# The second gate's weights are folded into the first mixture's down weights: ten extra columns in each down product

## The edit

For each expert the program now multiplies the down weights with the second gate and skip matrix (ten columns, the last one zero) on the chip. This is done in the filter stage: a transposed copy of the down weights comes in as two halves per expert, one expert per batch, and the products are kept in SBUF (`ahead`). When an expert opens in the first mixture, its ten columns are split into high and low and laid in front of each 256 columns of the down weights, so that each down product has 266 columns; after scaling, the rows carry the ten logits, and `choose_next` reads them there. The scaled copy `res`, its transposes, their copies and the gate products of the first mixture are gone. `kept` holds only the four columns behind the 256 of a row in the first mixture. `choose_next` moves from behind the sixth `h_lo` to behind the second, `weigh_next` from behind the hidden products to behind the fifth `h_lo`. The second mixture's computation stays as it was.

```diff
+L = E + 2
+            "ahead": sb("ahead", [128, E, NF, L]),
 # filter stage, SyncE
+            def load_turned(b, h):
+                if past(b, 1) or h > 0:
+                    sp.wait_ge(ahead_done, 2 * b + h)
+                src = w2_t[b_at(b), :, h * (F // 2):(h + 1) * (F // 2)].rearrange("o (c p) f -> p (o c) f", c=2)
+                sp.dma_start(turned[:], src).then_inc(turned_in, 16)
...
             with sp.Fori(1, B - 2) as c:
+                load_turned(c, 0)
                 move(c + 1, c)
+                load_turned(c, 1)
                 load_x(c + 2)
 # filter stage, ScalarE
+            def copy_ahead(b, h):
+                act.wait_ge(ahead_done, 2 * b + h + 1)
+                fs = slice(h * NF // 2, (h + 1) * NF // 2)
+                nc.scalar.activation(k["ahead"][:, b_at(b), fs].rearrange("p o f l -> p (o f) l"), p_ahead[:, fs],
+                                     ACT.Copy).then_inc(ahead_copied, 1)
...
                 copy_a(b + 1)
+                copy_ahead(b, 0)
                 copy_t(b)
+                copy_ahead(b, 1)
 # filter stage, TensorE
+            def look_ahead(b, h):
+                pe.wait_ge(turned_in, 32 * b + 16 * h + 16)
...
+                for f in range(h * NF // 2, (h + 1) * NF // 2):
+                    at = (f % (NF // 2)) * 128
+                    for c in range(2):
+                        mm = nc.tensor.matmul(p_ahead[:, f], turned[:, c, at:at + 128], wg2[:, c],
+                                              start=(c == 0), stop=(c == 1))
+                mm.then_inc(ahead_done, 1)
...
                 stage_a(b + 1)
+                look_ahead(b, 0)
                 stage_d(b, GP * b + 2 * GP)
+                look_ahead(b, 1)
 # mixture stage
-    L = E + 1
+    DX = D + L if first else D
+    Y = DX - D
+        K0 = D if first else 0
+        kept = sb("kept", [128, NB, ROW - K0])
-            res = sb("res", [128, NB, D])
-            res_t = sb("res_t", [128, 2, 2, 128])
 # ScalarE
+                    if first:
+                        e = field(act, table, s, EXPERT, E - 1)
+                        nc.scalar.activation(down_hi_w[:, :, 0:Y], k["ahead"][:, bass.ds(e, 1)].rearrange(
+                            "p o f l -> p (o f) l"), ACT.Copy)
-                for n in range(NB if first else 1):
-                    act.wait_ge(o_done, NB * s + n + 1)
-                    if first:
-                        if n == 0:
-                            act.wait_ge(x_kept, s + 1)
-                        nc.scalar.activation(res[:, n], p_o[n % 2][:, 0:D], ACT.Copy,
-                                             scale=kept[:, n, GATE:GATE + 1]).then_inc(res_copied, 1)
-                    if n == 0:
-                        copy_x(s + 1)
-                    if first and 1 <= n < NB - 1:
-                        copy_gt(s, n - 1)
+                act.wait_ge(o_done, NB * s + 1)
+                copy_x(s + 1)
 # VectorE
-                    if first:
-                        dve.wait_ge(res_copied, NB * s)
-                nc.vector.tensor_copy(kept, xin).then_inc(x_kept, 1)
+                nc.vector.tensor_copy(kept, xin[:, :, K0:]).then_inc(x_kept, 1)
-                dve.wait_ge(logits_done, NB * s + NB)
+                dve.wait_ge(rows_copied, NB * s + NB)
+                seen = rows[:, bass.ds(par, 1), :, 0:L].rearrange("p a n l -> p (a n) l")
+                if opening and first:
+                    e = field(dve, table, s, EXPERT, E - 1)
+                    dve.wait_ge(down_hi, NF * kord + 1)
+                    nc.vector.tensor_tensor(down_lo_w[:, :, 0:Y], k["ahead"][:, bass.ds(e, 1)].rearrange(
+                        "p o f l -> p (o f) l"), down_hi_w[:, :, 0:Y].bitcast(F32), ALU.subtract)
-                    if before is not None and f == 5:
-                        choose_next(before)
+                    if before is not None and f == 1:
+                        choose_next(before, (s + 1) & 1)
+                    if before is not None and f == 4:
+                        weigh_next(before, (s + 1) & 1)
-                    if first:
-                        dve.wait_ge(res_copied, NB * s + n + 1)
-                        ins = nc.vector.tensor_scalar(to, p_o[n % 2][:, 0:D], gate, None, ALU.mult)
+                        ins = nc.vector.tensor_scalar(to, p_o[n % 2][:, 0:DX], gate, None, ALU.mult)
 # TensorE
-                        mm = nc.tensor.matmul(p_o[n % 2][:, 0:D], h[:, f, tok], w[:, at],
+                        mm = nc.tensor.matmul(p_o[n % 2][:, 0:DX], h[:, f, tok], w[:, f],
-            def transpose_res(s, n):
-            def gate_logits(s, n):
...
-            def hidden(s, width, before):
+            def hidden(s, width):
                 for f in range(NF):
                     up(s, f, width)
-                    if before is not None and f == 0:
-                        transpose_res(before, NB - 2)
-                    if before is not None and f == 1:
-                        gate_logits(before, NB - 3)
-                        transpose_res(before, NB - 1)
-                    if before is not None and f == 2:
-                        gate_logits(before, NB - 2)
-                    if before is not None and f == 3:
-                        gate_logits(before, NB - 1)
```

More of the change, by code:

```diff
@@ L325, in filter_stage @@
         p_l_end = p_c[1][:, 0:G * E].rearrange("p (g e) -> p g e", e=E)
-        p_p = ps("p_p", [128, 512])[:, 0:2 * G * E].rearrange("p (a g e) -> p a g e", a=2, e=E)
+        p_p_bank = ps("p_p", [128, 512])
+        p_p = p_p_bank[:, 0:2 * G * E].rearrange("p (a g e) -> p a g e", a=2, e=E)
+        p_ahead = p_p_bank[:, 2 * G * E:2 * G * E + NF * L].rearrange("p (f l) -> p f l", l=L)
         consts_in, ma_in = sem("consts_in"), sem("ma_in")
+        wg2_in, turned_in = sem("wg2_in"), sem("turned_in")
+        ahead_done, ahead_copied = sem("ahead_done"), sem("ahead_copied")
         tables_in = [sem(f"tables_in{i}") for i in range(len(U_CHUNKS))]
@@ L417, in _ @@
             load_x(1)
+            sp.wait_ge(set_up, 5)
+            sp.dma_start(wg2[:, :, 0:E], w_gate2.rearrange("(c p) e -> p c e", c=2)).then_inc(wg2_in, 16)
+            for c in range(2):
+                sp.dma_start(wg2[:, c, E:E + 1], w_skip2[c * 128:(c + 1) * 128]).then_inc(wg2_in, 16)
+            load_turned(0, 0)
             move(1, 0)
+            load_turned(0, 1)
             load_x(2)
             with sp.Fori(1, B - 2) as c:
+                load_turned(c, 0)
                 move(c + 1, c)
+                load_turned(c, 1)
                 load_x(c + 2)
+            load_turned(B - 2, 0)
             move(B - 1, B - 2)
+            load_turned(B - 2, 1)
             sp.wait_ge(a_done, GP * B)
+            for h in range(2):
+                load_turned(B - 1, h)
             load_weights(sp, k, w1, w2, 0, k["first_raw"][0])
@@ L504, in _ @@
             copy_a(1)
+            copy_ahead(0, 0)
             copy_t(0)
+            copy_ahead(0, 1)
             with act.Fori(1, B - 1) as b:
@@ L508, in _ @@
                 copy_a(b + 1)
+                copy_ahead(b, 0)
                 copy_t(b)
+                copy_ahead(b, 1)
             copy_c(B - 1, B - 2)
+            for h in range(2):
+                copy_ahead(B - 1, h)
             copy_t(B - 1, last=True)
@@ L723, in ranks @@
                 pe.wait_ge(chosen, t + 1)
+                if lo == 0:
+                    pe.wait_ge(ahead_copied, 2 * t + 2)
                 if lo > 0:
@@ L730, in ranks @@
                                  start=True, stop=True).then_inc(ranks_done, 1)
+            def look_ahead(b, h):
+                pe.wait_ge(turned_in, 32 * b + 16 * h + 16)
+                if past(b, 1) and h == 0:
+                    pe.wait_ge(placed, b)
+                if past(b, 1) or h > 0:
+                    pe.wait_ge(ahead_copied, 2 * b + h)
+                for f in range(h * NF // 2, (h + 1) * NF // 2):
+                    at = (f % (NF // 2)) * 128
+                    for c in range(2):
+                        mm = nc.tensor.matmul(p_ahead[:, f], turned[:, c, at:at + 128], wg2[:, c],
+                                              start=(c == 0), stop=(c == 1))
+                mm.then_inc(ahead_done, 1)
             pe.wait_ge(ma_in, 16)
@@ L736, in _ @@
             pe.wait_ge(consts_in, 16 * 6)
-            pe.wait_ge(set_up, 4)
+            pe.wait_ge(set_up, 5)
+            pe.wait_ge(wg2_in, 48)
+            look_ahead(0, 0)
             stage_d(0, 2 * GP)
+            look_ahead(0, 1)
             with pe.Fori(1, B - 1) as b:
@@ L741, in _ @@
                 stage_a(b + 1)
+                look_ahead(b, 0)
                 stage_d(b, GP * b + 2 * GP)
+                look_ahead(b, 1)
             stage_bc(B - 1, B - 2)
+            for h in range(2):
+                look_ahead(B - 1, h)
             stage_d(B - 1, B * GP, last=True)
@@ L897, in mixture_stage @@
         w_raw = k["stage"][:, 0:WALL]
```

(90 more changed lines are left out.)

49 lines of the change are left out of this document (16 added, 33 removed).

## What the kernel has to compute

```python
# x: (8, 2496, 256); the filter is a circular convolution along the sequence, by FFT
x = irfft(rfft(x, axis=1) * (filt_r + 1j * filt_i), n=2496, axis=1).reshape(19968, 256)

# first mixture: 8 experts, D = 256, F = 1024, every token goes to its best expert
logits = x @ moe_w_gate
e = argmax(logits); gate = softmax(logits)[e]
x = gate * (relu(x @ moe_w1[e]) @ moe_w2[e])

# second mixture: only tokens with a positive skip score are computed
do = x @ moe2_w_skip > 0
logits = x[do] @ moe2_w_gate
e = argmax(logits); gate = softmax(logits)[e]
out = x.copy()
out[do] = x[do] + gate * (relu(x[do] @ moe2_w1[e]) @ moe2_w2[e])
```

## Baseline

| what | before |
|---|---|
| median of 3 runs | 2416.59 us (2415.11 to 2424.74) |
| profiled execution, its own time / span | 2409.77 us / 2408.0 us |
| TensorE busy, share of the span | 2136.0 us, 89% |
| VectorE / ScalarE / GpSimd busy | 1132.3 / 744.3 / 608.1 us |
| TensorE busy in 250 to 350 us (filter stage) | 94.8 of 100 us |
| TensorE busy in 1200 to 1400 us (first mixture) | 193.1 of 200 us |
| granted clock in 1200 to 1400 us | 0.99 |
| wait of TensorE before the inverse products (line 689), 200 to 650 us | 21.3 us |
| DMA busy share in 250 to 350 us / 1200 to 1400 us | 0.78 / 0.18 |

### Profiler output for the unedited kernel

How to read it: one execution, slowest core, us unless ns; L and a number is a source line. 1 busy time by engine, 2 the same in 40 slices (tenths; PEclk the granted TensorE clock), 3 DMA queues, 4 the chain that set the end, 5 groups by cost and what they waited for, 6 DMA issues and landing times. The chain is left out here.

```text
span 2408.0 us, 45919 instructions
## 1 busy us (share of the span) xinstructions
PE 2136.0 (89%) x13061; PEld 1795.7 (75%) x13062; DVE 1132.3 (47%) x2902; ACT 744.3 (31%) x1398; POOL 608.1 (25%) x629
## 2 busy tenths in 40 slices
PE   5999999999639999998999999999899089999996
PEld 2567666676429888888888889888888078889885
DVE  1245433444434554555545555455554246554553
ACT  1222232222113333333333343333433024332331
POOL 0031233311521332222332222332223102111111
PEclk7999999999859999999999999999899589999998
DMA  8866787777421211211112121211112023232311
GB/s 238 240 190 182 223 216 210 198 186 205 118 71 42 67 56 48 79 37 60 52 52 70 46 70 43 67 58 46 45 32 84 15 80 107 86 98 87 100 45 45
DMA packets 171122, 240.25 MB, mean 100 GB/s; under 512 B 21099, under 2 KB 141632, under 8 KB 170479
## 3 DMA queue, kind: packets, MB, share of 16 engines
q1 hardware_dynamic: 119471, 166.73, 24.1%
q0 software_dynamic: 29760, 50.81, 6.8%
q10 hardware_dynamic: 21632, 20.45, 3.0%
HBM read 137.75 MB, written 126.64 MB: 110 GB/s over the span
## 5 line engine op out<-in xcount | busy, mean ns | idle before, releaser
L1333 PE MATMUL mix_p_o<-mix_w_hi,mix_h_hi 128*128 128x256 f32 x1855 | 538.1, 290 | 14.1 <-DVE mix_rows L1264 6.5
L1333 PE MATMUL mix_p_o<-mix_w_lo,mix_h_hi 128*128 128x256 f32 x1832 | 517.1, 282 | 0.0
L1333 PE MATMUL mix_p_o<-mix_w_hi,mix_h_lo 128*128 128x256 f32 x1832 | 515.9, 282 | 0.0
L1047 POOL DMA_INDIRECT region<-mix_rows,mix_next_idx x168 | 164.2, 977 | 824.4 <-DVE mix_rows L1262 774.7
L1051 POOL DMA_INDIRECT out<-mix_rows,mix_out_idx x252 | 246.4, 978 | 476.0 <-DVE mix_rows L1264 402.8
L1333 PEld LDWEIGHTS mix_p_o<-mix_w_hi,mix_h_hi 128*128 128x128 f32 x1855 | 350.6, 189 | 21.0 <-issue 8.7
L1333 PEld LDWEIGHTS mix_p_o<-mix_w_hi,mix_h_lo 128*128 128x128 f32 x1832 | 346.1, 189 | 2.4
L1333 PEld LDWEIGHTS mix_p_o<-mix_w_lo,mix_h_hi 128*128 128x128 f32 x1832 | 345.2, 188 | 0.0
L444 POOL DMA_INDIRECT region<-rows,idx x192 | 192.2, 1001 | 485.2 <-issue 485.2
L1108 ACT ACTIVATE mix_h_hi<-mix_p_h 128x512 fp32r<-128x512 f32 x252 | 150.6, 598 | 368.0 <-PE mix_p_h L1312 366.4
L1312 PE MATMUL mix_p_h<-mix_x_hi,mix_w_hi 128*128 128x512 f32 (+1 forms) x504 | 210.9, 418 | 52.2 <-DVE mix_h_lo L1222 39.4
(11 more groups left out here) (174 smaller groups left out, 3047.6 us busy)
## 6 DMA issues: line engine op xcount, KB each, us to landing
mix_xin<-region SPq DMA_DIRECT2D x65, 520.0 KB, 3.7
stage<-w SPq DMA_DIRECT2D x32, 1024.0 KB, 5.3
stage<-x_t SPq DMA_DIRECT2D x48, 416.0 KB
a_dram<-a_out SPq DMA_DIRECT2D x48, 416.0 KB
c_dram<-c_out ACTq DMA_DIRECT2D x104, 192.0 KB, 2.2
rows<-c_dram SPq DMA_DIRECT2D x48, 416.0 KB
b_in<-a_dram SPq DMA_DIRECT2D x16, 768.0 KB, 9.2
region<-zero_rows SPq DMA_DIRECT2D x16, 520.0 KB, 3.2
```

Of the source, the lines that this page charges most:

```text
L1047: pool.indirect_dma_start(out=region[1], out_offset=bass.IndirectOffsetOnAxis(ap=next_idx[:, par, n:n + 1], axis=0), in_=rows[:, par, n], ...
L1333: mm = nc.tensor.matmul(p_o[n % 2][:, 0:D], h[:, f, tok], w[:, at], start=(f == 0 and i == 0), stop=(f == chunks - 1 and i == len(products ...
```

## On the chip

The edit cost 3.2% of the run time.

| | before | after |
|---|---|---|
| median | 2415.85 us (4 runs, 2414.11 to 2424.74) | 2495.76 us (4 runs, 2488.50 to 2498.18) |
| profiled execution, its span | 2408.0 us | 2491.8 us |
| start of the filter stage's last block of scatters | 652.62 us | 736.84 us |
| TensorE busy / idle up to there | 589.0 / 63.6 us | 650.1 / 86.8 us |
| from there to VectorE's copy to `kept` in the second tile of the first mixture | 81.3 us | 79.9 us |

The kernel became slower: the ratio is 1.0318, with a 95% interval of 1.0284 to 1.0352. The lines from the start of the last block of scatters on divide the two spans at the same instructions. The filter stage grew by 84.2 us, the whole difference of the spans (83.8 us).

The account below looks back on a forecast made before the run. TensorE was taken to set the first mixture's pace, about 27.4 us a tile. Saving 3.1 us over some 41 tiles, 127 us, less 8 (choice), 16 (look-ahead) and 10 (openings), gave 93 us: forecast 2324 us, range 2290 to 2390.

Parts of the forecast that it names:

- The look-ahead's size: Filter stage: 32 short passes a batch at 0.09 us, up to 23 us in eight batches, a third hidden, leaving 16 us.
- The gap before VectorE's copy: First mixture: copy to `kept` waits for GpSimd's scatters, 4.71 us late; at 16 elements wide it should no longer be held.
- The products taken away: First mixture, TensorE: four gate logits, 1.4 us, and eight transposes, 0.8 us, leave each tile; 2.6 us with restarts.
- the ten columns: First mixture, TensorE: wider down products cost 0.43 ns a column, so 96 of them give back 0.4 us a tile.
- the wait of 0.9 us: First mixture: TensorE's wait per tile before the hidden products, ended by VectorE's `h_lo`, expected to go entirely.
- The early choice on VectorE: First mixture: expert choice, moved early on VectorE, may take back 0.2 us a tile, 8 us.
- The price of an expert's opening: First mixture: eight openings with a register read and small copies ahead, perhaps 1.2 us each, 10 us.
- The strongest way to a slower time: Copy still held, early choice delaying third `h_lo` (16 us), look-ahead unhidden (23 us), openings 12 us: 2468 us; slower 0.05.

## Looking back

### Why the prediction was wrong

The forecast was 2324 us, some 93 us faster; the kernel took 2495.76 us, 3.2% slower than before. The main cause of the slowdown is the look-ahead in the filter stage (the products of the down weights with the second gate), which I had put at 16 us: with it that stage took 84.2 us longer, because TensorE paces the stage and the products stand on its path with weights that arrive late. The main cause why nothing stood against it is that a ring through VectorE, with a gap of 4.6 us in it, held the tiles of the first mixture back once TensorE had less to do: the next 40 tiles took 1112.7 us instead of 1110.2 us. Of the miss of 172 us some 68 us lie in the filter stage (84 instead of 16 us) and some 110 us in the tiles (109 us of gain forecast, 2.5 us of loss measured).

The look-ahead's size. I counted 32 passes a batch at 0.09 us, 23 us in all, with a third hidden behind a wait, and no time for the weights to arrive; that term failed. The passes took 43.5 us: sixteen took 1.85 us at the upper clock, 0.116 us each, and 3.58 us at the lower, where half of them ran. On top came 37.5 us of waiting for the second half of the weights, whose load was issued behind the next batch's input although its buffer was free. The forecast had no term for this wait. TensorE's busy time up to the last block of scatters grew by 61.1 us (589.0 to 650.1 us), so that besides the passes some 17.6 us went into the old products, which ran slower. Other waits shortened by 14.3 us: 43.5 + 37.5 + 17.6 - 14.3 = 84.3 us, against the 84.2 us. With a buffer for each half and early loads the waits went and the stage became 48.7 us shorter; this part is shown. The other 35.5 us, uncertain by some 10 us from trace to trace, is TensorE's longer busy time less shorter waits (52.5 - 17.0 us), of which the passes are 36.8 us. That the lower clock is the rest is argued only: a run with half of the passes was to isolate it, and three long stretches at the lower clock covered what it saved.

The gap before VectorE's copy. I read a gap of 4.71 us, which ended 0.25 us behind the last scatter of GpSimd, as a copy held by the scatters, and expected the copy of 16 elements to be free of it. This is the step that failed in the first mixture. The gap stayed at 4.6 us with the small copy. It comes with the jump back to the head of VectorE's loop over the tiles: with the loop written out for two tiles, so that it jumps back once for two, the gap was 1.1 to 1.3 us in every second tile and about 4.6 us in the others, in both kernels, and the copy of 1040 elements then ran amid the scatters. In most tiles the two ends fall together, probably since the scatters and the jump both follow VectorE's work on the rows. The trace of the kernel before could have told me: in four of its 40 tiles two to four scatters of the row still came behind the copy, and the gap was 4.62 to 5.03 us there too. The first tile of the loop, which VectorE enters without a jump, had a gap of 0.71 us, with no scatter beside it.

The Trainium skill, in SBUF — State Buffer (SBUF: two separate sides), says that a VectorE copy between fp32 tiles and a GpSimd operation lock each other out of a shared port. The traces show a hold, but a short one: in the changed kernel eight of the 40 small copies began 0.24 to 0.42 us before the end of a single scatter, and each ended with that scatter, after 0.25 to 0.42 us instead of 0.17 us. None was held for the length of a row. The Trainium skill states a mechanism that fits the gap in Runtime: NRT & Kernel Launch (Instruction fetch mechanics): a taken branch whose target is not in the window of fetched instructions stalls until it is fetched. The traces agree, with 4.6 us against 1.2 us, though they don't show the fetch itself.

The products taken away. I put them at 2.6 us a tile less 0.4 us for the ten columns, and the wait of 0.9 us at nothing afterwards, 3.1 us in all. The size of the work was nearly right: with VectorE's loop written out for two tiles in both kernels, TensorE was busy for 1050.2 us in the 40 tiles before the change and for 975.1 us after it, 1.9 us a tile against the 2.2 us. What failed is that this time would come off the tile. Each tile passes through a ring: the last row block on VectorE, the jump, the copy to `kept`, the first `h_lo`, then TensorE's fifth hidden product, which needs that `h_lo`'s buffer. Three of the four removed logits stood ahead of that product and had filled the time of the jump. Without them TensorE waited there: 94.0 us over 40 tiles instead of 37.1 us, and the products behind the waits ran at the low clock (the first of each three, 452 instead of 428 ns). With the loop written out for two tiles in both kernels, 47.6 us of the gain appeared (1083.9 against 1036.3 us).

What was right. The ten columns are cheap: 285 instead of 282 ns for a down product. The early choice on VectorE hardly delayed anything: the products behind it waited 2.0 us in all. The price of an expert's opening, 10 us in my sum, was not measured by itself; it is inside the 40 tiles.

The strongest way to a slower time that I named, 2468 us, had the copy still late and the look-ahead unhidden. That is the way it went, for the wrong reason in the copy and with a look-ahead over three times as dear as in that case (84.2 against 23 us). My chance for slower, 0.05, was too small: the forecast hung on one reading of one gap, which I had not tried on the other tiles.

With the loop written out for two tiles and the halves in buffers of their own and loaded early, the changed kernel took 2360.64 us, a ratio of 0.9799 (0.9728 to 0.9870) to the kernel before. But the loop alone brings the kernel before to 2383.00 us (0.9837, 0.9729 to 0.9945): the two intervals overlap, so whether the change then pays is open. One trace of each, on different chips, points to a gain: 1035.9 against 1083.9 us for the 40 tiles, 683.12 against 662.95 us up to the last block of scatters.

### What to carry to other kernels

Before TensorE's work is cut, follow the ring that passes through the other engines: time that the cut work filled can turn into a wait, and the lower clock can come with the wait. Work that moves into another stage has to be placed in that stage's queues: a load that is issued behind other loads comes late even where its buffer has long been free. A gap that ends together with another engine's work in most periods is no evidence of cause: look for the periods where the two part, and compare the gap in these.

### What the runs showed of the hardware

The jump back to the head of VectorE's long loop cost some 3.4 us in each tile (gaps of 4.6 against 1.2 us). Nothing of it was visible between two tiles of TensorE's own loop, where the last product of one tile and the first of the next started 0.12 us apart (1229.97 and 1230.09 us in the kernel before).

VectorE's copies beside GpSimd's scatters of 0.97 us each: eight copies of 16 elements that began 0.24 to 0.42 us before a scatter's end took until that end (0.25 to 0.42 us), while four that began 0.52 to 0.83 us before it took their usual 0.17 us. In the other direction, four scatters that began under a copy of 1040 elements took 1.06 to 1.20 us in the kernel before.

The granted clock fell to 0.50 from 290 to 298 us with sixteen products of ten columns (from 289.69 us, in the changed kernel with own buffers), although TensorE had not waited and counts as busy in all of that time. In another batch of the same execution the same passes kept the upper level (1.93 us for sixteen, from 454.89 us), and the clock fell behind them (0.50 from 458 to 462 us). In the execution with half of the passes the clock stayed at 0.50 through 24 us behind a wait of 2.38 us, while TensorE was busy without a break.
